# Keys before queries in the preparation of every attention head

## What was changed

The eight steps are numbered anew, with keys where the queries were: keys are split, transposed and projected first, and their bucket numbers are made first. The units in which the steps' places lie stay the same, and so do the places of SP0 and SP1. The request for the queries' swapped copy moves from unit 1 to unit 2. In the first head's preparation ScalarE and VectorE also split keys first, and GpSimd makes the first head's buckets ahead of splitting the second head's keys and queries instead of behind it.

```diff
-    QT0, QT1, KT0, KT1, PQ, PK, SP0, SP1 = range(8)
+    KT0, KT1, QT0, QT1, PK, PQ, SP0, SP1 = range(8)
+    KEYS, QUERIES = range(2)
...
-    SPLIT_ORDER = {"q": 2, "k": 4, "v": 6}
+    SPLIT_ORDER = {"k": 2, "q": 4, "v": 6}
...
-    BEFORE, AFTER = (QT0, KT0, PQ, PK, SP0, None), (QT1, KT1, None, None, SP1, None)
+    BEFORE, AFTER = (KT0, QT0, PK, PQ, SP0, None), (KT1, QT1, None, None, SP1, None)
...
-            if prepare and j == 1:
+            if prepare and j == 2:
                 swap_queries(h + 1)
...
                 bank = prep_space((h, step))
-                pe.wait_ge(s_bucket, n_bits(h, 1))
+                pe.wait_ge(s_bucket, n_bits(h, KEYS))
                 for i in range(HB):
...
             if j == 0 and step == 0:
-                pe.wait_ge(s_prep_act, n_copy(h, KT1))
+                pe.wait_ge(s_prep_act, n_copy(h, QT1))
                 pe.wait_ge(s_swap[s], n_swap(h))
...
+        act.wait_ge(s_first_k, DMA)
+        act.copy(k_split[:, 0, :, 0:D], k_raw[:, 0, 0]).then_inc(s_first_hi)
         act.wait_ge(s_first_q, DMA)
         act.copy(q_split[:, 0, :, 0:D], q_raw[:, 0, 0]).then_inc(s_first_hi)
-        act.wait_ge(s_first_k, DMA)
-        act.copy(k_split[:, 0, :, 0:D], k_raw[:, 0, 0]).then_inc(s_first_hi)
-        for step in (QT0, QT1, KT0, KT1, SP0, SP1):
+        for step in (KT0, KT1, QT0, QT1, SP0, SP1):
             copy_prep(0, step)
...
             if j == 0:
                 dve.wait_ge(s_prep_act, n_copy(h, SP1))
-                dve.wait_ge(s_bucket, n_bits(h, 0))
+                dve.wait_ge(s_bucket, n_bits(h, QUERIES))
...
-            dst = (bucket, bucket_b)[side]
+            dst = (bucket_b, bucket)[side]
...
         split_head(0, "v")
-        split_head(1, "qk")
         for side in range(2):
             make_buckets(0, side)
+        split_head(1, "kq")
         split_head(1, "v")
...
             if j == 0 and h + 2 < HEADS:
-                split_head(h + 2, "qk")
+                split_head(h + 2, "kq")
```

More of the change, by code:

```diff
@@ L197, in lsh_attention_then_two_moe_layers @@
     CONST, ROUTE_CONST = 4 + NBITS, 6 + E
-    QT0, QT1, KT0, KT1, PQ, PK, SP0, SP1 = range(8)
-    COPY_OF = {QT0: 0, QT1: 1, KT0: 2, KT1: 3, SP0: 4, SP1: 5}
+    KT0, KT1, QT0, QT1, PK, PQ, SP0, SP1 = range(8)
+    COPY_OF = {KT0: 0, KT1: 1, QT0: 2, QT1: 3, SP0: 4, SP1: 5}
+    KEYS, QUERIES = range(2)
     def n_prep(h, step):
@@ L253, in use_step @@
             if step in (PQ, PK):
-                use((h, step), s_bits, n_bits(h, step - PQ))
+                use((h, step), s_bits, n_bits(h, step - PK))
             else:
@@ L590, in prep_head @@
             if step in (QT0, QT1, KT0, KT1):
-                if step in (QT0, KT0):
+                if step in (KT0, QT0):
                     if h == 0:
-                        pe.wait_ge(s_split_dve, 1 if step == QT0 else 2)
+                        pe.wait_ge(s_split_dve, 1 if step == KT0 else 2)
                     else:
-                        pe.wait_ge(s_split, n_split(h, "q" if step == QT0 else "k"))
-                src, half = (q_split, step - QT0) if step < KT0 else (k_split, step - KT0)
+                        pe.wait_ge(s_split, n_split(h, "k" if step == KT0 else "q"))
+                src, half = (k_split, step - KT0) if step < QT0 else (q_split, step - QT0)
                 bank = prep_space((h, step))
@@ L601, in prep_head @@
             elif step in (PQ, PK):
-                src, ready = (q_hl, QT1) if step == PQ else (k_hl, KT1)
+                src, ready = (k_hl, KT1) if step == PK else (q_hl, QT1)
                 bank = prep_space((h, step))
@@ L939, in copy_prep @@
             if step in (QT0, QT1, KT0, KT1):
-                if h >= 2 and step == QT0:
+                if h >= 2 and step == KT0:
                     act.wait_ge(s_score, 2 * NB * (h - 1))
-                dst, scale, half = (q_hl, 1.0, step - QT0) if step < KT0 else (k_hl, SHRINK, step - KT0)
+                dst, scale, half = (k_hl, SHRINK, step - KT0) if step < QT0 else (q_hl, 1.0, step - QT0)
                 act.activation(dst[:, s, half * HALF:(half + 1) * HALF], bank[:, 0:HALF], ACT.Copy,
@@ L1037, in act_program @@
             if u == UNITS - 5:
-                act.wait_ge(s_prep, n_prep(HEADS - 1, KT1))
+                act.wait_ge(s_prep, n_prep(HEADS - 1, QT1))
                 act.wait_ge(s_split, n_split(HEADS - 1, "v"))
@@ L1196, in add_halves @@
         def add_halves(h, side):
-            dve.wait_ge(s_prep, n_prep(h, PQ + side))
+            dve.wait_ge(s_prep, n_prep(h, PK + side))
             if h >= 1:
                 dve.wait_ge(s_bucket, n_bits(h - 1, side))
-            src = prep_ps[:, prep_bank[h, PQ + side], 0:2 * NB * NBITS].rearrange("p (j a i) -> p j i a", a=2, i=NBITS)
+            src = prep_ps[:, prep_bank[h, PK + side], 0:2 * NB * NBITS].rearrange("p (j a i) -> p j i a", a=2, i=NBITS)
             dve.reduce_sum(projected[:, side], src, axis=AX.X).then_inc(s_bits)
@@ L1252, in split_item_lo @@
                               ALU.subtract).then_inc(s_lo)
-        for n, (raw, split) in enumerate(((q_raw, q_split), (k_raw, k_split))):
+        for n, (raw, split) in enumerate(((k_raw, k_split), (q_raw, q_split))):
             dve.wait_ge(s_first_hi, n + 1)
@@ L1510, in split_head @@
                     if h >= 2:
-                        pool.wait_ge(s_prep, n_prep(h - 2, KT1))
+                        pool.wait_ge(s_prep, n_prep(h - 2, QT1))
                 pool.tensor_scalar(split[:, :, 0:D], raw[:, slot, one], 1.0, 0.0, ALU.mult, ALU.add).then_inc(s_split)
@@ L1530, in make_buckets @@
             pool.wait_ge(s_weigh, WEIGH * n_bits(h, side))
-            if h >= 2 and side == 0:
+            if h >= 2 and side == QUERIES:
                 pool.wait_ge(s_pen, (h - 1) * NB)
-            if h >= 2 and side == 1:
+            if h >= 2 and side == KEYS:
                 pool.wait_ge(s_prep, n_prep(h - 2, SP1))
-            dst = (bucket, bucket_b)[side]
+            dst = (bucket_b, bucket)[side]
             with nc.allow_low_precision(reason="bucket numbers are below 2 ** NBITS, exact in bfloat16"):
```

## The computation

```python
# q, k, v: (2, 8, 768, 64) float32; proj: (64, 6)
q_bits = (np.einsum('bhsd,dk->bhsk', q, proj) > 0).astype(np.int64)
k_bits = (np.einsum('bhsd,dk->bhsk', k, proj) > 0).astype(np.int64)
q_bucket = np.sum(q_bits * powers, axis=-1)      # powers = 1, 2, 4, ... 32
k_bucket = np.sum(k_bits * powers, axis=-1)
mask = q_bucket[:, :, :, None] == k_bucket[:, :, None, :]
scores = scale * np.matmul(q, k.transpose(0, 1, 3, 2))
scores = np.where(mask, scores, -1000000000.0)
attn = softmax(scores)
return np.matmul(attn, v)
```

## Baseline

| | before |
|---|---|
| time, median of 3 (lowest to highest) | 727.08 us (726.94 to 727.39) |
| profiled execution: time, and span in the profile | 728.45 us, 726.3 us |
| TensorE busy in the span | 686.9 us, 95% |
| VectorE | 572.6 us, 79% |
| ScalarE | 460.8 us, 63% |
| GpSimd | 287.6 us, 40% |
| mean granted TensorE clock | 0.98 |

### Profiler output for the unedited kernel

One profiled execution on the slowest core, in us unless ns is written; L12 is line 12 of the kernel. 1 busy time (PEld: TensorE's weight loads), 2 busy tenths in 40 slices (PEclk: granted clock), 3 DMA queues, 4 the chain that ended last, 5 costly groups with the idle time before them and its releaser, 6 DMA issues.

```text
span 726.3 us, 12482 instructions
## 1 busy us (share of the span) xinstructions
PE 686.9 (95%) x4081; PEld 626.7 (86%) x4081; DVE 572.6 (79%) x1064; ACT 460.8 (63%) x926; POOL 287.6 (40%) x490
## 2 busy tenths in 40 slices
PE   4999999999999998899999799999999999899997
PEld 4899999999899976789999798999999987688886
DVE  1989899889799998697777779767577766499994
ACT  2888888889888878664454256534334444387872
POOL 6544545455744585673424623132132002112201
PEclk9999999999999999799999999999999998899999
DMA  5031220214020000122121221721122437589991
GB/s 153 23 100 41 80 87 23 89 51 145 23 89 23 23 23 1 58 88 88 61 83 33 86 59 31 258 65 54 59 88 87 142 118 277 188 295 394 372 353 36
DMA packets 43876, 78.99 MB, mean 109 GB/s; under 512 B 3993, under 2 KB 22433, under 8 KB 43808
## 3 DMA queue, kind: packets, MB, share of 16 engines
q1 hardware_dynamic: 41680, 74.26, 30.6%
q0 software_dynamic: 1280, 3.65, 1.4%
q10 hardware_dynamic: 848, 0.22, 0.1%
HBM read 63.99 MB, written 8.39 MB: 100 GB/s over the span
## 4 chain that ended last, share of the span: by engine, by line
PE 53%; DVE 5%; issue 1%; ACT 1%; DMA 1%; POOL 0%; POOLq 0%; DVEq 0%; ACTq 0%
PE psum L732 22%; PE psum L753 13%; PE psum L872 6%; PE psum L912 6%; DVE w_split L1251 2%; PE psum L773 1%; PE psum L889 1%; DMA xr<-y_rows,gather_row 1%; PE psum L764 1%; DVE x_ops L1246 1%; PE psum L849 1%; PE psum L656 0%; DVE u L1338 0%; PE psum L672 0%; PE psum L813 0%
## 5 line engine op out<-in xcount | busy, mean ns | idle before, releaser
L732 PE MATMUL psum<-x_ops,w_split 128*128 128x384 f32 x1008 | 190.7, 342 | 5.7 <-DVE tokens L1338 4.3
L732 PEld LDWEIGHTS psum<-x_ops,w_split 128*128 128x128 f32 x1008 | 179.5, 191 | 13.2 <-DVE tokens L1338 5.8
L1251 DVE TENSOR_TENSOR w_split<-weight_raw,w_split 128x512 fp32r<-128x512 f32 (+1 forms) x158 | 144.0, 946 | 2.7 <-ACT w_split L997 2.7
L997 ACT CAST w_split<-weight_raw 128x512 fp32r<-128x512 f32 (+1 forms) x158 | 107.5, 725 | 20.2 <-PE psum L753 18.1
L1220 DVE CUSTOM_DVE_ANT_0 masked<-psum,penalty 128x768 f32<-128x768 f32 x96 | 91.3, 951 | 24.6 <-issue 12.9
L956 ACT CAST et_hi<-psum 128x384 fp32r<-128x384 f32 x192 | 88.7, 488 | 32.8 <-PE psum L642 32.3
L1229 DVE TENSOR_TENSOR et_lo<-psum,et_hi 128x384 fp32r<-128x384 f32 x192 | 97.1, 545 | 2.7 <-ACT et_hi L956 2.3
L963 ACT ACTIVATE exps<-masked,row_bias 128x768 f32<-128x768 f32 x96 | 91.2, 950 | 6.7 <-DVE row_bias L1220 6.6
L642 PE MATMUL psum<-ident,exps 128*128 128x128 f32 x576 | 91.9, 273 | 3.0 <-DVE et_lo L1229 2.0
L753 PE MATMUL psum<-w_split,act_hi 128*128 128x512 f32 x288 | 91.6, 399 | 0.0
L1575 POOL TENSOR_TENSOR weight_raw<-weight_raw 128x256 f32<-128x256 f32 x24 | 19.2, 800 | 151.2 <-DVE w_split L1251 98.4
(11 more groups left out here) (178 smaller groups left out, 1273.4 us busy)
## 6 DMA issues: line engine op xcount, KB each, us to landing
weight_raw<-in_moe_w_dram SPq DMA_DIRECT2D x46, 512.0 KB, 5.8
q_lh<-q_hl SPq DMA_DIRECT2D x32, 192.0 KB, 3.0
weight_raw<-in_moe_w_gate_dram SPq DMA_DIRECT2D x12, 512.0 KB, 3.6
weight_raw<-in_moe_w_val_dram SPq DMA_DIRECT2D x12, 512.0 KB, 3.5
weight_raw<-in_moe_w_out_dram SPq DMA_DIRECT2D x12, 512.0 KB, 3.6
xs<-in_moe_w_dram SPq DMA_DIRECT2D x9, 512.0 KB, 6.0
raw_more<-in_moe_w_dram SPq DMA_DIRECT2D x9, 512.0 KB, 5.7
v_raw<-in_v_dram SPq DMA_DIRECT2D x8, 384.0 KB, 4.8
```

The lines of the kernel that those rows point to most:

```text
L732: m = pe.matmul(psum[:, bank_of(at), 0:HALF], weight(i + of_sums, part)[:, w], x_ops[:, n, x_part, kk], start=(n in (0, 1, 4) and kk == 0 ...
L997: act.copy(weight(i, 0)[:, cols], raw_of(i)[:, cols]).then_inc(s_hi)
L1251: dve.tensor_tensor(weight(i, 1)[:, cols], raw_of(i)[:, cols], weight(i, 0)[:, cols].bitcast(f32), ALU.subtract).then_inc(s_lo)
```

## Expected

TensorE was taken to bound attention and stay the limit after it. From 727.1 us, 6.5 us for the later heads and 2.1 us for the first head were subtracted, giving 718.5 us, range 715.5 to 722.5.

## Timing with the edit

New time over old: 0.990, so faster.

| | before | after |
|---|---|---|
| time, median (lowest to highest) | 727.01 us (725.05 to 727.39, 4 runs) | 718.98 us (718.67 to 719.49, 4 runs) |
| ratio, with 95% interval | | 0.990 (0.9876 to 0.9924) |
| profiled execution: time, and span | 728.45, 726.3 us | 719.49, 717.4 us |
| TensorE busy in the span | 686.9 us, 95% | 686.4 us, 96% |
| VectorE | 572.6 us | 573.3 us |

The kernel became 8.0 us faster by the medians, 7.3 us by the ratio (5.5 to 9.0); the two profiled spans differ by 8.9 us. TensorE does the same work (686.4 against 686.9 us), so what went is idle time.

What follows compares the result with a forecast made beforehand.

Steps and rivals of the forecast that it cites:

- TensorE as the limit: Attention, 19 to 268 us: TensorE sets the pace, idle only 8.6 us in all, mostly waiting for key buckets; VectorE about 90%.
- The later heads, 6.5 us of 7.4: Heads after the first: key buckets come about 2.8 us earlier, ending 7.4 us of TensorE waits; 6.5 us counted as gained.
- The first head, 2.1 us: First head's preparation: GpSimd free and keys first, key buckets near 12.9 instead of 15.07 us, scores about 2.1 us earlier.
- The sum: Whole kernel: 727.1 - 6.5 - 2.1 = 718.5 us, the gain lasting to the end because TensorE stays the limit after attention.
- The other side: Attention: VectorE takes up all TensorE's waits leave, GpSimd's late head 1 split adds 2.99 us; about 730 us, slower 0.04.

## Afterwards

### Why the prediction was right

The main cause of the measured 8.0 us (727.01 to 718.98 us) is a wait that went away. TensorE sets the pace of attention, and its matmuls that spread the next head's key buckets stood at a place in its program order where GpSimd had not yet made those buckets: in the 15 heads prepared during the units it waited 12 times, 7.5 us in all. With keys projected one unit earlier 0.3 us is left. Two runs show that this, and not the order itself, is the cause. With keys first, but the later heads' spreading made to wait for the query buckets too, the wait was 7.6 us again and the kernel took 725.25 us beside 726.91 us before. With the old order, but the spreading put later in the same unit, the wait was gone in the later heads and the kernel took 718.72 us beside the same 726.91.

**TensorE as the limit.** The prediction said that TensorE is busy for all but 8.6 us of 249 us in attention and that its idle time is what can be gained. From the first to the last mask its busy time stayed (255.21 and 254.55 us) while the stretch fell from 266.26 to 258.67 us. Right.

**The later heads, 6.5 us of 7.4.** Key buckets were to come a unit earlier, and the wait for them to go. Of its 7.4 us I took off 0.9 us because VectorE, about 90% busy, might take up a part. It did not: the stretch became 7.6 us shorter. VectorE's idle time ahead of the mask that the profile lays to no releaser fell from 12.9 to 4.1 us, and was 12.9 us again with the wait put back: VectorE had been held up by TensorE's wait and moved up with it, at 239.4 us of work in 258.67 us. The discount was the term that was mis-sized, 6.5 for 7.6.

**The first head, 2.1 us.** The key buckets stood at 12.90 us, forecast "near 12.9", and the spreading of the buckets over the partitions began 2.17 us earlier. The condition named, that the queries' swapped copy has landed, held: TensorE's view lists no wait for it, though it was requested at 10.11 instead of 8.57 us. The first mask gained 1.81 us, since the two penalties ahead of it (VectorE's comparison of key and query buckets) took 1.67 us instead of 0.97, beside GpSimd's split of the second head's inputs; the prediction had no term for that. With the later heads' wait put back, so that only the first head's part of the gain was left, the time was 2.1 us below the kernel before, 0.7 to 3.6. With the first head's spreading alone made to wait for both buckets, the first mask came 1.55 us later, but the total (717.23 us) did not show it; how much of the first head's gain reaches the end is known no better than this.

**The sum.** 7.6 + 1.8 = 9.4 us are gained at the last mask, against 8.6 forecast. The spans differ by 8.9 and the medians by 8.0. Of the 0.5 us between the mask and the end of the span, 0.4 came after attention, where the later layers took 428.3 instead of 427.9 us in the two profiled executions; of the rest up to the medians no run tells more than that times of one kernel scatter, 724.2 to 728.8 us for the kernel before in one session. So the mechanism was right, but that the forecast of 718.5 us lies only 0.5 us from the median is luck: two errors nearly cancel, a gain in the later heads put too low and a gain at the end of attention that the time does not show in full.

**The other side.** The rival had VectorE take up all that the wait leaves, which it did not, and GpSimd deliver the second head's split late, for about 730 us. In the changed kernel TensorE did not wait 2.99 us for it: the transposes of that head's keys began at 16.06 us, and the weight load ahead of them had stood idle for 0.21 us. The profile lists no other wait of these transposes for a split by GpSimd.

### What to carry to other kernels

On an engine that sets the pace and works in program order, look for a step whose input takes a detour over two other engines; here 7.5 us of such waits cost 7.6 us. Of two operands prepared one after the other, begin with the one whose path to the pacing engine is longer, or move its use behind work that is ready. Whether a neighbour that is 90% busy will take away part of the gain, ask of its own idle time: here that had the same cause as TensorE's, and nothing was lost.

### What the runs showed that was not expected

VectorE's penalty, the comparison of key and query buckets, takes 0.41 us as a rule (median of 96: 416 ns). In the first head it grew to 1.67 us for two in the changed kernel, to 2.07 us for two with the second head's split put back ahead of the buckets, and to 1.19 us for one with the first head's spreading waiting for both buckets, each time while GpSimd's splits, and in the last two cases the memsets behind them, ran beside it. In the changed kernel the pair ended at 16.13 us, 0.21 us behind GpSimd's subtraction that ran from 14.92 to 15.92 us:

```profile
14.92 1.00 POOL L1515 TENSOR_TENSOR k_split<-k_raw,k_split 128x384 fp32r<-128x384 f32 x1
```

The same distance returns at the end of attention, beside another GpSimd instruction that ends at 272.89 us, with the penalty ending at 273.11 us. The kernel before has such a penalty of 1.77 us there too, so the change did not bring the effect about; it moved the first head's penalties beside GpSimd's work.

```profile
271.06 1.83 POOL L1585 TENSOR_TENSOR x_ops<-xs,x_ops 128x768 fp32r<-128x768 f32 x1
...
271.34 1.77 DVE L1212 TENSOR_SCALAR penalty<-key_bucket,bucket 128x768 bf16<-128x768 bf16 x1
```

The Trainium skill's page "SBUF — State Buffer", section "Who interferes with whom", says that VectorE in a two-port mode and GpSimd share a pair of ports as an exclusive lock, and that the later one waits for the whole instruction of the other. The durations here agree with such a block; that the penalty runs in that mode no run here shows.

The clock behind attention differs between executions of kernels that do the same work there: a mean of 0.94 over the second layer's first 46 us in the profiles of before and after, 1.00 over its first 50 us in that of the run whose first head waited for both buckets. It differs again in the third layer: behind a wait for gathered rows, 24 equal matmuls took 7.28 us in the changed kernel and 5.72 us in that run. From the first product to the end, six executions of six kernels took from 423.6 to 428.3 us. A change of 1 to 2 us ahead of that stretch is better read from the trace, at the point where the stretch begins, than from the total.
